# Attention groups placed among the blocks of the first MLP layer, with x handed over in on-chip memory

### Which function is being tuned?

```python
# attention: q, k, v are (4, 8, 768, 64); n_global = 8, n_local = 96; float32
rel = pos[:, None] - pos[None, :]
is_global = pos[None, :] < n_global
is_local = (rel >= 0) & (rel < n_local)
dist = np.where(is_global & ~is_local, n_local, np.abs(rel))
scores = q @ k.T / sqrt(D) - slopes[h] * dist          # -1e9 where neither global nor local
a = np.exp(scores - max);  a = a / (sum(a) + 1e-9)
x = (a @ v)                                            # as (3072 tokens, 512)
# first MLP layer: w_in (512, 2048), w_out (2048, 512)
h = x @ w_in;  g = h * np.cos(h);  x = g @ w_out
# second MLP layer, other weights of the same shapes
h = np.maximum(x @ w_in, 0.0);  out = h * h @ w_out
```

### What does the change do?

- Groups are ordered by batch, then pair of query blocks, then pair of heads; eight of them fill one tile of 512 tokens. Groups 0 to 10 run ahead of the first layer; groups 11 to 47 are placed one by one in its pairs of steps, between the up and down blocks.
- The two parts of x are written by ScalarE and VectorE straight into `x_parts`, without HBM. The first layer's result goes to HBM as one float32 tensor and is split when it is loaded again.
- w_out is not kept: each step of both layers loads its 128 rows again (256 KB), and GpSimd splits them into one of 3 buffers.
- q and k come per group (two blocks of 128 rows), keys behind them are moved on chip, and ScalarE copies all their transposes.
- The hidden rows are copied to on-chip memory first. VectorE makes the angle of the sine in 4 operations (before: one on ScalarE, three on VectorE, and an absolute value on ScalarE). hs and act_a have 4 buffers, g 3.

The core of the diff; code lines that a "..." replaces are of the same kind or serve other inputs:

```diff
-            def tile(layer):
-                def step(i, par):
-                    for f in range(FC):
-                        ...
-                        elif f + 2 < FC:
-                            up(i, par, f + 2)
-                        elif not is_tile(i, LAST):
-                            up(i + 1, 1 - par, f + 2 - FC)
-                        down(i, f, layer)
@@ TensorE: 96 pairs of steps, 48 in layer one; AHEAD = 11, GROUPS = 48 @@
+            def pair(p, window):
+                F, G = 2 * p, p + AHEAD
+                if F + 3 < STEPS_ALL:
+                    up(F + 3, window)
+                if window and G < GROUPS:
+                    scores(G)
+                down(F, window)
+                if window and G + 1 < GROUPS:
+                    transpose_qk(G + 1)
+                if F + 4 < STEPS_ALL:
+                    up(F + 4, window)
+                if window and G - 1 < GROUPS:
+                    turn_probs(G - 1)
+                down(F + 1, window)
+                if window and G - 1 < GROUPS:
+                    attend(G - 1)
...
@@ ScalarE @@
+            def round_x(G):
+                i, j = G // PER_TILE, place(G)[2]
+                act.wait_ge(attended, G + 1)
+                if i >= 2:
+                    act.wait_ge(hidden_ready, FC * (i - 1))
+                act.copy(x_parts[i % 2][:, 0, j, x_cols(G)], psum[:, out_bank(G), 0:PAD]).then_inc(x_hi_ready, 1)
...
+            def pair(p, window):
+                ...
+                if window and G - 2 < GROUPS:
+                    round_x(G - 2)
+                if F + 3 < STEPS_ALL:
+                    front(F + 3)
+                if window and G < GROUPS:
+                    exps(G)
+                if window and G + 1 < GROUPS:
+                    copy_qk(G + 1)
+                ...
+                for n in (F + 2, F + 3):
+                    if n < STEPS:
+                        sine(n)
+                if F + 2 < STEPS_ALL:
+                    round_g(F + 2)
+                if F + 4 < STEPS_ALL:
+                    front(F + 4)
+                if F + 3 < STEPS_ALL:
+                    round_g(F + 3)
+                if window and G - 1 < GROUPS:
+                    copy_probs(G - 1)
...
@@ VectorE @@
+            def angle(F):
+                h, a = hs[:, F % 4], act_a[:, F % 4]
+                ...
+                dve.tensor_scalar(turns[:], h, INV_TWO_PI, 0.25, ALU.mult, ALU.add).then_inc(angle_steps, 1)
+                ...
+                dve.tensor_scalar(turns[:], turns[:], ROUND, -ROUND, ALU.add, ALU.add).then_inc(angle_steps, 1)
+                ...
+                dve.scalar_tensor_tensor(out=a, in0=turns[:], scalar=-TWO_PI_HEAD, in1=h, op0=ALU.mult, op1=ALU.add).then_inc(angle_steps, 1)
+                ...
+                dve.scalar_tensor_tensor(out=a, in0=turns[:], scalar=-TWO_PI_TAIL, in1=a, op0=ALU.mult, op1=ALU.add).then_inc(angle_ready, 1)
...
+            def pair(p, window):
+                ...
+                if window and G - 2 < GROUPS:
+                    low_x(G - 2)
+                if F + 2 < STEPS:
+                    angle(F + 2)
+                if window and G < GROUPS:
+                    reduces(G)
+                if F + 3 < STEPS:
+                    angle(F + 3)
+                if window and G < GROUPS:
+                    invert(G)
+                ...
+                for n in (F + 2, F + 3):
+                    if n < STEPS_ALL:
+                        gate(n)
+                if F + 2 < STEPS_ALL:
+                    low_g(F + 2)
+                if window and G - 1 < GROUPS:
+                    copy_probs(G - 1)
+                if F + 3 < STEPS_ALL:
+                    low_g(F + 3)
...
@@ GpSimd @@
+            def split_out(F):
+                pool.wait_ge(w_out_loaded[F % 2], 16 * (F // 2 + 1))
+                if F >= 3:
+                    pool.wait_ge(down_done, KC * (F - 2))
+                row, hi, lo = w_out_raw[:, F % 2], w_out_hi[:, F % 3], w_out_lo[:, F % 3]
+                pool.tensor_scalar(hi, row, 1.0, 1.0, ALU.mult, ALU.mult).then_inc(w_out_hi_ready, 1)
+                pool.wait_ge(w_out_hi_ready, F + 1)
+                pool.tensor_tensor(lo, row, hi.bitcast(F32), ALU.subtract).then_inc(w_out_ready, 1)
...
+            def window():
+                for G in range(AHEAD):
+                    move_tail(G + 1)
+                    if G:
+                        normalise(G - 1)
+                    split_in(G)
+                normalise(AHEAD - 1)
```

More of the change, by code:

```diff
@@ new lines, in build, with score_bank, turned_bank @@
+            with ExitStack() as two:
+                x_raw = sb("x_raw", [P, KC, NT], F32, two)
+        works = act_a[:].rearrange("p a n -> p (a n)")
+        rel, col, is_local, is_far, mask = (works[:, WB * n:WB * (n + 1)] for n in range(5))
+        psum = ctx.enter_context(nc.psum_tensor("psum", [P, 8, NT], F32))
+        T_BANK, GEN_BANK = 6, 7
+        def score_bank(G, h):
+            return 2 * (G % 2) + h if G < AHEAD else 6 + h
+        def turned_bank(G, h):
+            return 4 + h if G < AHEAD - 1 else 6 + h
@@ L211, in groups @@
[L211 to L244, removed]
+        y_stored = [sem(f"y_stored{i}") for i in range(KC)]
         FLAG_STEPS = 8
         MASK_STEPS = 10
-        TURNS = [[(0, 0), (0, 1), (0, 2), (0, 3)], [(1, 0), (1, 1), (1, 2), (1, 3)],
-                 [(1, T - 3), (1, T - 2), (1, T - 1)], [(0, 4), (0, 5)]]
@@ L275, in copy_turned @@
[L275 to L285, removed]
+        PAIR_COUNT = 2 * TILES * FC // 2
+        L1_PAIRS = STEPS // 2
@@ L400, in _, with load_qk @@
-            load_qk(0, 0)
-            def window():
-                load_qk(0, 1)
-                batches(sp, step, lag=3)
-                for s in x_stored:
-                    sp.wait_ge(s, 32 * ALL_GROUPS // 2)
+            def load_qk(G):
+                b, r, j = place(G)
+                if G >= 3:
+                    sp.wait_ge(qk_transposed, G - 2)
+                for i, src in enumerate((k, q)):
+                    for h in range(2):
+                        rows = src[b, 2 * j + h, PAD * r:PAD * r + PAD]
+                        sp.dma_start(raw[:, G % 3, i, :, D * h:D * h + D], rows.rearrange("(t p) d -> p t d", p=P))\
+                          .then_inc(qk_loaded[G % 3], 16)
@@ new lines, in _ @@
+            load_qk(0)
+            def window():
+                load_qk(1)
+                load_qk(2)
+                load_values(0)
+                for m in range(2):
+                    load_w_in(m)
+                for G in range(AHEAD):
+                    if G:
+                        load_qk(G + 2)
+                        load_values(G)
+                        if G < 10:
+                            load_w_in(G + 1)
+                    if G >= AHEAD - 2:
+                        load_w_out(G - AHEAD + 2)
+                load_qk(AHEAD + 2)
+                load_values(AHEAD)
+                load_w_in(11)
+                load_w_out(2)
+                load_w_in(12)
+                load_w_out(3)
+                for p in range(L1_PAIRS):
+                    pair(p, True)
+                    if p < 2:
+                        load_w_in(13 + 2 * p)
+                        if p == 0:
+                            load_w_in(14)
@@ L414, in general, with each @@
                 sp.sem_inc(gen_stored, 1)
[L416 to L418 removed]
+                def each(b, j):
+                    sp.wait_ge(gen_stored, 16 * (UNITS * b + 2 * j * T) + 1)
                     rows = [x[bass.ds(b, 1)] for x in (q, k, v)]
@@ L483, in _ @@
+                load_x(0)
+                for F in range(4):
+                    load_w_out(F)
+                for p in range(L1_PAIRS):
+                    pair(p, False)
+            paths(sp, window, general)
+            for p in range(L1_PAIRS, PAIR_COUNT):
+                pair(p, False)
+            store(2 * TILES - 1)
+            for s in y_stored:
+                sp.wait_ge(s, 16 * 2 * TILES)
         @block.gpsimd
@@ L519, in step @@
-            def step(b, g):
-                b_, g_, there = behind(b, g, 1)
-                if there:
-                    pool.wait_ge(row_inv_ready, groups(b_, g_) + 1)
-                    pool.sem_inc(wait_passed[0], 1)
-                    for u in range(4):
-                        w = P if g_ % 3 == 0 and u < 2 else WIDTH
-                        pool.tensor_scalar(probs[:, g_ % 3, u, 0:w], probs[:, g_ % 3, u, 0:w],
-                                           row_inv[:, g_ % 3, u:u + 1], 1.0, ALU.mult, ALU.mult).then_inc(probs_normed, 1)
-                if g % 3 != 0 and not is_tile(b, B):
-                    m = 2 * (g // 3) + g % 3 - 1
-                    split_piece(PAIRS * b + m // 2, m % 2, 2 * PAIRS * b + m, PAIRS * b + m // 2 + 1)
@@ L534, in window, with split_in @@
-            def window():
-                batches(pool, step, lag=1)
+            def split_in(m):
+                f = m % FC
```

(199 more changed lines are left out.)

865 lines of the change are left out of this document (382 added, 483 removed).

### What did one profiled run look like?

One profiled execution on the slowest core, in us unless ns is written; L12 is line 12 of the kernel. 1 busy time (PEld: TensorE's weight loads), 2 busy tenths in 40 slices (PEclk: granted clock), 3 DMA queues, 4 the chain that ended last, 5 costly groups with the idle time before them and its releaser, 6 DMA issues.

```text
span 1324.0 us, 18435 instructions
## 1 busy us (share of the span) xinstructions
PE 1260.6 (95%) x6256; PEld 1001.7 (76%) x6256; DVE 641.6 (48%) x1454; ACT 506.0 (38%) x1110; POOL 218.0 (16%) x335
## 2 busy tenths in 40 slices
PE   4887887899999999999999999999999999999999
PEld 2666665688787787887887778888888888888887
DVE  5887886455656556556557762222222222222222
ACT  2666665444545444445445442221122222222211
POOL 1777776000000000000004880000000000000000
PEclk9999998899999999999999999999999999999999
DMA  4888897200300303003005333020020020200000
GB/s 110 206 212 217 208 223 206 90 0 1 127 1 13 116 0 114 16 0 127 0 1 183 103 113 110 0 96 1 1 96 0 21 75 0 95 0 0 32 1 32
DMA packets 132978, 97.61 MB, mean 74 GB/s; under 512 B 60064, under 2 KB 107296, under 8 KB 132896
## 3 DMA queue, kind: packets, MB, share of 16 engines
q1 hardware_dynamic: 132896, 96.56, 24.8%
HBM read 65.08 MB, written 31.46 MB: 73 GB/s over the span
## 4 chain that ended last, share of the span: by engine, by line
PE 82%; DVE 6%; issue 3%; ACT 2%; POOL 2%; SPq 2%; DMA 2%; DVEq 0%; ACTq 0%; POOLq 0%
PE psum L581 13%; PE psum L582 13%; PE psum L583 13%; PE psum L748 7%; PE psum L749 7%; PE psum L750 7%; PE psum L742 6%; PE psum L743 6%; PE psum L744 6%; POOL probs L527 2%; DMA w_stage<-in_moe_w_out_dram 1%; PE psum L630 1%; PE psum L650 1%; ACT probs L782 1%; DVE probs L943 1%
## 5 line engine op out<-in xcount | busy, mean ns | idle before, releaser
L1049 DVE TENSOR_TENSOR g_lo<-act_h,g_hi 128x512 fp32r<-128x512 f32 x192 | 139.7, 727 | 371.4 <-ACT g_hi L822 371.4
L581 PE MATMUL psum<-x_parts,w_in_hi 128*128 128x512 f32 x768 | 304.6, 397 | 4.6 <-issue 3.4
L582 PE MATMUL psum<-x_parts,w_in_hi 128*128 128x512 f32 x768 | 304.6, 397 | 0.0
L583 PE MATMUL psum<-x_parts,w_in_lo 128*128 128x512 f32 x768 | 304.5, 396 | 0.0
L837 ACT ACTIVATE act_h<-psum 128x512 f32<-128x512 f32 x96 | 57.3, 597 | 418.1 <-PE psum L583 418.1
L581 PEld LDWEIGHTS psum<-x_parts,w_in_hi 128*128 128x128 f32 x768 | 144.6, 188 | 39.6 <-issue 4.5
L582 PEld LDWEIGHTS psum<-x_parts,w_in_hi 128*128 128x128 f32 x768 | 144.6, 188 | 37.0 <-issue 1.5
L583 PEld LDWEIGHTS psum<-x_parts,w_in_lo 128*128 128x128 f32 x768 | 144.6, 188 | 35.2
L742 PE MATMUL psum<-g_hi,w_out_hi 128*128 128x512 f32 x384 | 153.0, 398 | 1.2 <-DVE g_lo L1049 1.2
L748 PE MATMUL psum<-w_out_hi,g_hi 128*128 128x512 f32 x384 | 152.2, 396 | 0.2 <-DVE g_lo L1049 0.2
L743 PE MATMUL psum<-g_lo,w_out_hi 128*128 128x512 f32 x384 | 152.0, 396 | 0.0
(11 more groups left out here) (79 smaller groups left out, 1510.6 us busy)
## 6 DMA issues: line engine op xcount, KB each, us to landing
w_stage<-in_moe_w_in_dram SPq DMA_DIRECT2D x32, 256.0 KB, 3.2
w_stage<-in_moe_w_out_dram SPq DMA_DIRECT2D x32, 256.0 KB, 2.9
raw<-in_q_dram SPq DMA_DIRECT2D x32, 192.0 KB, 3.3
raw<-in_k_dram SPq DMA_DIRECT2D x32, 192.0 KB, 3.8
x_hi_dram<-x_stage SPq DMA_DIRECT2D x48, 128.0 KB, 2.6
x_lo_dram<-x_stage SPq DMA_DIRECT2D x48, 128.0 KB, 3.0
x_parts<-x_hi_dram SPq DMA_DIRECT2D x6, 1024.0 KB, 6.3
x_parts<-x_lo_dram SPq DMA_DIRECT2D x6, 1024.0 KB, 8.4
```

Source lines behind the costliest of these rows:

```text
L581: pe.matmul(to, hi, x_parts[par][:, 0, c], start=(c == 0), stop=False)
L582: pe.matmul(to, hi, x_parts[par][:, 1, c], start=False, stop=False)
L583: last = pe.matmul(to, lo, x_parts[par][:, 0, c], start=False, stop=(c == KC - 1))
L1049: dve.tensor_tensor(g_lo[:, f % 2], act_h[:, f % 4], g_hi[:, f % 2].bitcast(F32), ALU.subtract).then_inc(g_lo_ready, 1)
```

### What were the times without the change?

| | |
|---|---|
| time, median of 3 runs | 1324.86 us (1323.99 to 1330.97) |
| span of the profiled execution | 1324.0 us |
| TensorE busy | 1260.6 us (95%) |
| VectorE busy | 641.6 us (48%) |
| ScalarE busy | 506.0 us (38%) |
| GpSimd busy | 218.0 us (16%) |
| chain that ended last | TensorE 82%, VectorE 6%, issue 3%, ScalarE 2%, GpSimd 2% |
| moved by DMA | 97.61 MB, mean 74 GB/s |

### What happened to the run time?

Faster: a run takes 2.8% less time than it did.

The changed kernel takes 1289.46 us (median of 4 runs, 1287.40 to 1290.78) beside 1327.47 us of the kernel before; the ratio is 0.9719, 95% interval 0.9701 to 0.9738. Forecast was 1302 us, a gain of 23 us; measured is one of 38. The kernel before took 1325.1 to 1326.5 us beside the later runs, and against those the gain is 36 to 37 us.

A forecast was written before the change was run, and what follows sets the result against it. TensorE was taken to bound the kernel, its 1074 us of MLP matmuls fixed. From 1324.9 us, 18 (groups), 3 (start) and 2 (smaller hand-over) were subtracted: 1302 us, range 1284 to 1317.

The forecast's parts named there:

- TensorE sets the end, and only the first 240 us can be won: Whole kernel: 4608 MLP matmuls take 1074 us on TensorE; the change can only win in the 240 us before them.
- Groups at 3.8 us inside the MLP, 0.48 us saved each: First layer: 37 of 48 groups move between MLP blocks, at 3.8 us for 4.28 us; 18 us saved.
- Start and hand-over from attention to the layers, 3 + 2 us: Start gains 3 us, as the first group needs two q and k blocks, not six; smaller hand-over after group 10, 2 us.
- The other engines keep up: Pair of steps with a group, 15 us: VectorE needs 11 us of it, so it fits with a pair of lag.
- w_out per step goes to an idle GpSimd: MLP: splitting w_out in each step falls to GpSimd, claimed idle there; no time was added for it.
- The way to a slower kernel: VectorE-ScalarE chain outlasts a pair by 1.2 us: 37 pairs give back 44 us, kernel takes 1346 us; slower 0.04.

### Why was the prediction right in its direction and 12.5 us too high?

The changed kernel takes 1289.5 us for 1327.5, a gain of 38 us; I had forecast 1302, a gain of 23. The main cause is the one I named: 37 of the 48 attention groups (a pair of heads, two blocks of queries) now run between the matmul blocks of the first layer, where TensorE has other work to fill its waits. There a group costs 3.57 us; in the dense phase, where groups ran one after another ahead of the layers, it cost 4.28, with 0.74 of it idle: 37 x 0.71 = 26 us. Without those 37 groups the changed kernel took 1161.1 us, which prices them at 3.47 us each. A second cause was not in the change's plan at all: the down matmuls, the second product of each layer, run faster since their two operands now start at the same place within 256 bytes of a partition; with them moved 32 bytes apart the changed kernel took 1299.8 us, so this is 10.3 us of the gain. That came by luck of the new memory layout.

- **TensorE sets the end, and only the first 240 us can be won: half right.** TensorE does set the end. But I took the 4608 matmuls of the MLP, 1074 us, as fixed. Their pitch, the distance of neighbouring starts, was 233.3 ns; in the second layer it is now 232.9 for up, the first product, and 227.0 for down. The step that failed is treating a measured pitch as a property of the matmul; it belonged to the addresses. The kernel before, with 224 unused bytes a partition ahead of x_parts and nothing else, took 1296.6 us for 1326.1, more than my whole forecast gain.
- **Groups at 3.8 us inside the MLP, 0.48 us saved each: mechanism right, size off.** I had added 0.26 us a group to TensorE's own 3.54 for switching between short and 512-column matmuls, without a row for it. Measured is 3.57: switching costs next to nothing. The term was 18 us and is 26.
- **Start and hand-over from attention to the layers, 3 + 2 us: too small.** The first down matmul starts at 252.38 us before and at 85.90 after, 166.5 us earlier, with four up blocks ahead of it in both; 37 groups at 4.28 are 158.4 of it, and 8.1 us are start and hand-over together. The first scores alone are 9.0 us earlier, so nothing was gained between them and the first down matmul, the hand-over included. I saw the smaller loads and not that the first copies waited 5.00 us behind VectorE's mask work: with those copies on ScalarE alone, the kernel before took 4.4 us less.
- **The other engines keep up: right among the groups, wrong behind them.** VectorE is busy 71 of 100 us with groups and TensorE does not wait. I did the sum only for pairs of steps with a group. In the last tile of layer one there is no group, but GpSimd splits the second layer's w_in beside w_out, and VectorE's operations go from 0.4 to 0.8 us to 0.7 to 1.3 us each. VectorE then needs 76.0 us for 12 steps, 12.7 us a pair, where TensorE needs 11.05. With the w_in split cut to one column of each block the kernel took 1276.0 us: 13.4 us are lost there. I had written that w_out per step goes to an idle GpSimd, and forgot that GpSimd is not idle in that tile and that its work slows VectorE. The kernel before split both weights in that tile too, and its TensorE did not stand: two of its VectorE operations read the hidden rows from PSUM and stayed at 0.69 us. Both read them from on-chip memory now and take 1.22 us. My estimate from these figures: at 0.69 us a pair would need 12.7 - 2.1 = 10.6 us of VectorE, less than TensorE's 11.05. The Trainium skill, page "SBUF — State Buffer", section "Who interferes with whom", says that a VectorE instruction with two inputs in on-chip memory contends with a GpSimd instruction that reads it. The traces agree, with 1223 ns for 693 of such an operation, and 688 ns where one input lay in PSUM. It also says that tensor_scalar can run in a two-port mode and then contends with GpSimd; 1063 ns for 564 agrees, though no trace shows the mode.
- **The way to a slower kernel (a chain between VectorE and ScalarE longer than a pair, 1346 us): did not come.** No wait of TensorE is seen between 120 and 660 us.

The terms, from the traces: 26.3 (groups) + 8.1 (start and hand-over) - 13.4 (last tile) + about 16.5 (matmul pitch, from pairs of steps of 11.249 us in layer one and 11.200 in layer two before and 11.053 after, 48 of each) = 37.5 us, for 38.5 between the two profiled spans. The pitch term is larger than the 10.3 us that came back when the down operands were moved apart, because this sum counts all pairs at the pitch without groups and the pairs of layer one before also hold small gaps; so the split between the first and last term is good to some 5 us.

Against the forecast, groups gave some 8 us more, start and hand-over 3 more, and the two effects that I had not foreseen, the faster matmuls and the lost time in the last tile, nearly cancel (16.5 - 13.4). That they do is luck.

What the change is worth by itself is read at equal placement of the operands. With no operands alike it is 1325.1 to 1299.8, 25 us; with all alike 1296.6 to 1276.5, 20 us. The traces say where the 5 us go: by the block starts a group costs 3.50 us inside the MLP when no operands are alike (14.704 - 11.200) and 3.65 when all are (14.530 - 10.880), and 37 x 0.15 = 5.4 us. Among the groups the matmuls stay at 229.1 to 229.4 ns and do not reach 226.7. The mechanism behind the placement stays open: nothing here shows why 0 apart is fast, or why 64 apart is fast in one layer and slow in the other.

### What carries over to other kernels?

Filling an engine's waits with other work pays what the waits were, and switching TensorE between kinds of matmuls cost little here; but do the sum of the other engines for every stage of the new schedule, also for the stage after the interleaved work has run out, and with the durations that they have beside what the others do in that stage. A copy from PSUM to on-chip memory can make the operations that read it slower where GpSimd works beside them. When matmuls run back to back, see where their two operands start within 256 bytes of a partition, and try the padding that makes these places equal: 32 and 96 bytes gave 10 and 4 us here, 224 bytes 30. Before crediting a rewrite compare both kernels at the same placement.

### What did the runs show of the hardware?

- Back-to-back fp32r matmuls of 128x512 with a weight load each are 226.7 ns apart when stationary and moving operand start at the same place within 256 bytes of a partition, and 232 to 233.5 ns when they are 32 or 128 bytes apart; 64 apart gave 228.8 ns in one layer and 232.0 to 233.5 in the other. All at a granted clock of 1.00, the level of 2.4 GHz. In the kernel before this is 1326.1 against 1296.6 us. The Trainium skill, page "SBUF — State Buffer", section "Who interferes with whom", lists two read ports for TensorE, one for the moving operand and one for the weights, as independent. That section does not speak of placement, and here the placement of one operand against the other changes the pitch by 3%. Whether the ports are the reason no run shows.
- While GpSimd splits two float32 pieces of 128x512 a step, the six VectorE operations on 128x512 float32 data in on-chip memory take 0.74 to 1.33 us each; among the groups, with one such piece a step and the normalisation, they take 0.43 to 0.77. In the kernel before, operations with one of two inputs in PSUM stayed at 0.69 us beside the same splits, and those with both in on-chip memory went from 0.68 and 0.69 to 1.00 and 1.02.
- Placing the four short blocks of a group between blocks of 512-column matmuls costs little beyond their own work: 3.50, 3.57 and 3.65 us a group with no, half and all operands alike, beside 3.54 us of TensorE's work a group in the dense phase.
